# Blocks 1 to 15 turned by DVE's 32 by 32 transposes and SBUF-to-SBUF DMAs instead of TensorE's transposes

### What does this kernel compute?

```python
# x: 2 x 4096 x 192, weight_gen: 2 x 4096 x 8 x 7; two MLPs 192 -> 2048 -> 192, all float32
w = softmax(weight_gen, axis=-1)
out[b, s, h] = sum over k of w[b, s, h, k] * x_pad[b, s + k, h]     # 7 taps, 8 heads of 24
x = out.reshape(8192, 192)
h = x @ w_in1;  x = (h - tanh(h)) @ w_out1
h = x @ w_in2;  P = a0 + a1*h + a2*h*h + a3*h*h*h
Q = 1 + |b0|*|h| + |b1|*h*h
out = (P / (Q + 1e-6)) @ w_out2
```

### What was edited?

The turn of blocks 1 to 15 is taken off PE. DVE transposes the 32 by 32 squares of the mixed rows, four instructions for a block, in chunks 1 to 4 of the second half's first section (chunks 5 and 6 in pass 0). 32 DMAs on the SP queue, of 32 partitions and 512 bytes each, then carry the squares from `mixed_t` to `in_lo[0]` and, twice, to `mid_rest`, once all sixteen first up products of the pass are done. `input_high` moves from chunk 0 to chunk 4 of the second section, `input_low` from chunk 0 to chunk 5, both now with SBUF sources. Tokens stand in another order within a block, so the store of a block becomes four DMAs. Block 0 is still turned by PE, with its columns put in the new order by the splits. The last mixing addition writes `mix_sum`, and the taps' centring moves from chunk 4 to chunk 5.

```diff
...
+SQ = 32

...
     ROWS = TPB + LOOK
+    LANDED = 16 * (P // SQ) * (D + D1) // SQ
     MIX_STEPS = 2 * K - 1
...
-        mixed = sb("mixed", [P, TPB * D])
+        mixed_t = sb("mixed_t", [P, TPB * D])

...
-        turned, split1_hi, in1_ready = map(sem, ("turned", "split1_hi", "in1_ready"))
+        turned, in1_landed, split1_hi, in1_ready = map(
+            sem, ("turned", "in1_landed", "split1_hi", "in1_ready"))

...
                 eng.wait_ge(step, base + j)
-                wait(eng, turned, blk)
-                eng.tensor_tensor(mixed[:, own], total, product, ALU.add).then_inc(finished, 1)
+                eng.tensor_tensor(total, total, product, ALU.add).then_inc(finished, 1)
                 return
...
                 eng.wait_ge(block_in, block_loads(blk))
-                wait(eng, finished, blk)
+                wait(eng, turned, blk)
             if k >= 3:
...
                               ALU.subtract).then_inc(done or up_ready[i], 1)
...
+        def by_token(tile):
...
+            return tile.rearrange("p (a t i) -> p t a i", t=TPB, i=SQ)
...
                     sp.wait_ge(res_ready, n - 1)
-                    sp.dma_start(out_runs[:, bass.ds((n - 2) * (TPB * D), TPB * D)], res[:, :]).then_inc(stored, 16)
+                    for t in range(TPB):
+                        sp.dma_start(out_runs[:, bass.ds(((n - 2) * TPB + t) * D, D)].rearrange("(a i) d -> i a d", i=SQ),
+                                     res[t * SQ:(t + 1) * SQ, :].rearrange("i (a d) -> i a d", d=D)).then_inc(stored, 16)
                 if known(n, 0, NB - 2):
...
                     load(n + 2)
+                if known(n, 0, NB - 1):
+                    sp.wait_ge(turned, n + 2)
+                    sp.wait_ge(hid1_ready, (n + 1) * NC)
+                    for a_ in range(P // SQ):
+                        cols, rows = slice(a_ * P, (a_ + 1) * P), slice(a_ * SQ, (a_ + 1) * SQ)
+                        for b_ in range(D // SQ):
+                            squares = mixed_t[rows, b_ * P:(b_ + 1) * P]
+                            if b_ < P // SQ:
+                                sp.dma_start(in_lo[0][b_ * SQ:(b_ + 1) * SQ, cols].bitcast(F32),
+                                             squares).then_inc(in1_landed, 16)
+                            else:
+                                for first in (0, D1):
+                                    row = first + b_ * SQ - P
+                                    sp.dma_start(mid_rest[row:row + SQ, cols], squares).then_inc(in1_landed, 16)
...
             iterations(sp, body)
-            sp.wait_ge(stored, 16 * NB)
+            sp.wait_ge(stored, 16 * TPB * NB)
...
+            def input_high_0():
+                act.wait_ge(turned, 1)
+                nc.scalar.copy(by_token(in_hi[0][:, :]),
+                               hid[:, 2, :].rearrange("p (t a i) -> p t a i", t=TPB, i=SQ)).then_inc(split1_hi, 1)
+                nc.scalar.copy(by_token(in_tail[0][0:D1, :]),
+                               hid[0:D1, 3, :].rearrange("p (t a i) -> p t a i", t=TPB, i=SQ)).then_inc(split1_hi, 1)
...
             def input_high(blk):
-                act.wait_ge(turned, blk + 1)
-                nc.scalar.copy(in_hi[0][:, :], hid[:, 2, :]).then_inc(split1_hi, 1)
-                nc.scalar.copy(in_tail[0][0:D1, :], hid[0:D1, 3, :]).then_inc(split1_hi, 1)
+                act.wait_ge(in1_landed, blk * LANDED)
+                nc.scalar.copy(in_hi[0][:, :], in_lo[0][:, :].bitcast(F32)).then_inc(split1_hi, 1)
+                nc.scalar.copy(in_tail[0][:, :], mid_rest[:, :]).then_inc(split1_hi, 1)
...
                 nc.scalar.copy(up_hi[0][:, cols], raw_up[:, 0, cols]).then_inc(up_hi_ready[0], 1)
-            input_high(0)
+            input_high_0()
             act.wait_ge(raw_down_in, 16)
...
                                                  bias=slope[:, 0:1], scale=slope[:, 1:2]).then_inc(slope_ready, 1)
-                        if half == 1 and cc == 0 and has1(n + 1):
+                        if half == 1 and cc == 4 and has1(n + 1):
                             input_high(n + 1)
...
                                 act.wait_ge(g1_ready, n * NC + half * HALF + 3 + 2 * cc)
-                                if half == 1 and has1(n + 1):
-                                    act.wait_ge(in1_ready, n + 2)
                             elif 1 <= cc < HALF - 1 or last(n):
...
         def _(pe):
-            def turn(tile):
+            def turn_0():
                 for t in range(TPB):
-                    nc.tensor.transpose(hid[:, 2, t * P:(t + 1) * P], tile[:, t * D:t * D + P], ident[:, :])
+                    nc.tensor.transpose(hid[:, 2, t * P:(t + 1) * P], mix_sum[:, t * D:t * D + P], ident[:, :])
                 for t in range(TPB):
-                    mm = nc.tensor.transpose(hid[0:D1, 3, t * P:(t + 1) * P], tile[:, t * D + P:(t + 1) * D], ident[:, :])
+                    mm = nc.tensor.transpose(hid[0:D1, 3, t * P:(t + 1) * P],
+                                             mix_sum[:, t * D + P:(t + 1) * D], ident[:, :])
                 mm.then_inc(turned, 1)
...
             pe.wait_ge(share_ready, 1)
-            turn(mixed)
+            turn_0()
             pe.wait_ge(up_ready[0], 2)
...
                             up(1, c, hid[:, cc % 2, :], hid2_ready)
-                        if half == 1 and cc == 0 and has1(n + 1):
-                            pe.wait_ge(g1_ready, n * NC + HALF + 7)
-                            pe.wait_ge(mixed_ready, n + 2)
-                            turn(mixed)
                         if last(n) and half == 0 and cc < LAG2:
...
         def _(dve):
+            def input_low_0():
+                dve.wait_ge(split1_hi, 1)
+                nc.vector.tensor_tensor(by_token(in_lo[0][:, :]), hid[:, 2, :].rearrange("p (t a i) -> p t a i", t=TPB, i=SQ),
+                                        by_token(in_hi[0][:, :].bitcast(F32)), ALU.subtract)
+                dve.wait_ge(split1_hi, 2)
+                nc.vector.tensor_tensor(by_token(in_tail[0][D1:P, :]),
+                                        hid[0:D1, 3, :].rearrange("p (t a i) -> p t a i", t=TPB, i=SQ),
+                                        by_token(in_tail[0][0:D1, :].bitcast(F32)), ALU.subtract).then_inc(in1_ready, 1)
...
             def input_low(blk):
                 dve.wait_ge(split1_hi, 2 * blk + 1)
-                nc.vector.tensor_tensor(in_lo[0][:, :], hid[:, 2, :], in_hi[0][:, :].bitcast(F32), ALU.subtract)
+                nc.vector.tensor_tensor(in_lo[0][:, :], in_lo[0][:, :].bitcast(F32), in_hi[0][:, :].bitcast(F32),
+                                        ALU.subtract)
                 dve.wait_ge(split1_hi, 2 * blk + 2)
-                nc.vector.tensor_tensor(in_tail[0][D1:P, :], hid[0:D1, 3, :], in_tail[0][0:D1, :].bitcast(F32),
+                nc.vector.tensor_tensor(in_tail[0][D1:P, :], mid_rest[D1:P, :], in_tail[0][D1:P, :].bitcast(F32),
                                         ALU.subtract).then_inc(in1_ready, 1)
...
+            def squares(blk, t):
...
+                if t == 0:
+                    dve.wait_ge(mixed_ready, blk + 1)
+                    wait(dve, in1_landed, (blk - 1) * LANDED)
+                turning = nc.vector.transpose(mixed_t[:, :].rearrange("p (b t i) -> p t b i", t=TPB, i=SQ)[:, t, :, :],
+                                              mix_sum[:, t * D:(t + 1) * D].rearrange("p (b i) -> p b i", i=SQ))
+                if t == TPB - 1:
+                    turning.then_inc(turned, 1)
...
             weight_low(nc.vector, 0, raw_up, cols=FIRST_COLS)
-            input_low(0)
+            input_low_0()
             weight_tail_low(nc.vector, 0, raw_up, cols=REST_COLS, done=up_rest_ready, pieces=2)
...
                 dve.wait_ge(down2_done, (n - 1) * NC)
-                wait(dve, stored, 16 * (n - 2))
+                wait(dve, stored, 16 * TPB * (n - 2))
                 nc.vector.tensor_copy(res[:, :].rearrange("p (i t) -> p i t", i=2),
...
                             mix_step_of(nc.vector, 1, HALF + cc)
-                        if half == 1 and known(n, 0, NB - 2) and cc == (HALF - 1 if isinstance(n, int) and n == 0 else 4):
+                        if half == 1 and known(n, 0, NB - 1):
+                            if isinstance(n, int) and n == 0:
+                                pieces = {5: (0, 1), 6: (2, 3)}.get(cc, ())
+                            else:
+                                pieces = (cc - 1,) if 1 <= cc <= TPB else ()
+                            for t in pieces:
+                                squares(n + 1, t)
+                        if half == 1 and known(n, 0, NB - 2) and cc == (HALF - 1 if isinstance(n, int) and n == 0 else 5):
                             taps_centre(n + 2)
...
                                                            op0=ALU.add, op1=ALU.mult).then_inc(num_ready, 1)
-                        if half == 1 and cc == 0:
-                            if has1(n + 1):
```

(3 more changed lines are left out.)

### What does the profiler show before the change?

One profiled execution on the slowest core, in us unless ns is written; L12 is line 12 of the kernel. 1 busy time (PEld: TensorE's weight loads), 2 busy tenths in 40 slices (PEclk: granted clock), 3 DMA queues, 4 the chain that ended last, 5 costly groups with the idle time before them and its releaser, 6 DMA issues.

```text
span 1313.0 us, 20487 instructions
## 1 busy us (share of the span) xinstructions
PE 1259.5 (96%) x6016; PEld 1069.2 (81%) x6016; DVE 1157.2 (88%) x1770; ACT 1199.4 (91%) x1940; POOL 977.1 (74%) x712
## 2 busy tenths in 40 slices
PE   1989999999999999999999999999999999999987
PEld 1668888888888888888888888888888888888765
DVE  6989988889998888988888998888989888898798
ACT  2479999999999999999999999999999999999987
POOL 5688797877879777788877878887787978744533
PEclk9999999999999999999999999999999999999989
DMA  8311000000100101010010101001010010000000
GB/s 191 100 34 34 1 28 20 12 33 12 33 0 12 33 12 33 0 45 0 12 33 12 33 0 33 13 12 33 12 33 0 12 33 12 1 1 13 1 12 13
DMA packets 12256, 31.57 MB, mean 24 GB/s; under 512 B 1220, under 2 KB 7490, under 8 KB 11712
## 3 DMA queue, kind: packets, MB, share of 16 engines
q1 hardware_dynamic: 11936, 31.19, 7.8%
q10 hardware_dynamic: 288, 0.00, 0.0%
HBM read 24.89 MB, written 6.29 MB: 24 GB/s over the span
## 4 chain that ended last, share of the span: by engine, by line
PE 89%; DVE 7%; POOL 1%; issue 1%; DMA 1%; ACT 0%; SPq 0%; DVEq 0%; POOLq 0%
PE acc L437 24%; PE hid L410 9%; PE hid L411 9%; PE hid L412 9%; PE hid L413 8%; PE hid L414 8%; PE acc L419 4%; PE acc L418 4%; PE acc L422 4%; PE acc L420 4%; PE acc L421 4%; DVE work L577 1%; DVE work L663 1%; DVE work L564 1%; DVE hid L571 1%
## 5 line engine op out<-in xcount | busy, mean ns | idle before, releaser
L272 POOL TENSOR_TENSOR g_lo<-g,g_hi 128x512 fp32r<-128x512 f32 x256 | 335.9, 1336 | 172.3 <-ACT g_hi L317 171.0
L287 POOL TENSOR_TENSOR work<-work 128x512 f32<-128x512 f32 x256 | 332.7, 1300 | 140.2 <-ACT work L374 137.8
L437 PE MATMUL acc<-down,work 128*128 128x192 f32 x2048 | 378.8, 328 | 7.6 <-DVE work L577 7.6
L437 PEld LDWEIGHTS acc<-down,work 128*128 128x128 f32 x2048 | 343.5, 190 | 38.9 <-DVE work L577 20.9
L410 PE MATMUL hid<-in_hi,up_hi 128*128 128x512 f32 x512 | 239.2, 467 | 13.4 <-DVE g L613 5.0
L613 DVE TENSOR_TENSOR g<-hid,g 128x512 f32<-128x512 f32 x256 | 174.7, 689 | 58.5 <-ACT g L346 57.2
L659 DVE TENSOR_TENSOR work<-work,hid 128x512 f32<-128x512 f32 x256 | 174.6, 682 | 56.9 <-ACT work L370 55.3
L374 ACT ACTIVATE work<-work,slope 128x512 f32<-128x512 f32 x256 | 208.0, 812 | 0.0
L412 PE MATMUL hid<-in_hi,up_lo 128*128 128x512 f32 x512 | 203.7, 398 | 0.0
L411 PE MATMUL hid<-in_lo,up_hi 128*128 128x512 f32 x512 | 203.5, 398 | 0.0
L413 PE MATMUL hid<-in_tail,up_tail_hi 128*128 128x512 f32 x512 | 203.3, 397 | 0.0
(11 more groups left out here) (75 smaller groups left out, 2041.0 us busy)
## 6 DMA issues: line engine op xcount, KB each, us to landing
x_rows<-in_x SPq DMA_DIRECT2D x14, 960.0 KB
out<-res SPq DMA_DIRECT2D x16, 384.0 KB, 2.3
work<-in_moe_w_in SPq DMA_DIRECT2D x2, 1024.0 KB, 11.3
work<-in_moe_w_in SPq DMA_DIRECT2D x4, 512.0 KB, 14.2
taps<-in_weight_gen SPq DMA_DIRECT2D x16, 112.0 KB, 2.0
work<-in_moe_w_out SPq DMA_DIRECT2D x1, 1536.0 KB, 23.8
down<-in_moe_w_out SPq DMA_DIRECT2D x1, 1536.0 KB, 10.3
x_rows<-in_x SPq DMA_DIRECT2D x1, 768.0 KB
```

The costliest lines, as they stand in the source:

```text
L272: nc.gpsimd.tensor_tensor(g1_lo[:, cc, :], g1[:, cc % G_SLOTS, :], g1_hi[:, cc, :].bitcast(F32), ALU.subtract).then_inc(lo1_ready, 1)
L287: nc.gpsimd.tensor_tensor(quad[:, jj % W_SLOTS, :], quad[:, jj % W_SLOTS, :], lin[:, jj % A_SLOTS, :], ALU.mult).then_inc(q_ready, 1)
L437: mm = nc.tensor.matmul(acc2[:, t // 2, t % 2 * D:(t % 2 + 1) * D], acts[:, t * P:(t + 1) * P], down2[:, c, :], start=(c == 0 and t % 2 == ...
```

### How fast was the old version?

| | |
|---|---|
| median of 3 runs | 1312.39 us (1311.17 to 1314.13) |
| profiled execution | 1314.82 us, span 1313.0 us |
| PE busy | 1259.5 us, 96% |
| ACT busy | 1199.4 us, 91% |
| DVE busy | 1157.2 us, 88% |
| POOL busy | 977.1 us, 74% |
| share of the chain that ended last | PE 89%, DVE 7% |
| store of one block (`out<-res`, 384 KB), issue to landing | 2.3 us, median |
| one pass, 577 to 655 us | PE busy 78.00 of 78 us, ACT 74.64, DVE 69.27, POOL 62.39 |
| mean granted TensorE clock | 0.997 of full speed |

### What was expected?

PE was taken to bound steady passes, busy in all 78.00 us, with DVE level with it. 1312 + 14 (fourteen passes) + 5 (pass 0) + 1 (last store) = 1332 us, between 1312 and 1345.

### Did it help?

Run time went up by 10.4%.

The kernel after takes 1451.18 us (median of 4 runs, 1446.84 to 1451.43) against 1313.25 us for the kernel before in the same comparison: a ratio of 1.1044, 95% interval 1.1027 to 1.1061. The change makes it 10.4% slower. The profiled execution has a span of 1444.7 us, with PE busy in 89% of it (96% before), ACT in 84%, DVE in 83%, and a mean granted clock of 0.961 (0.997 before).

What follows compares the result with a forecast made beforehand.

Steps and rivals of the forecast that it cites:

- the place of the split: Second section, after chunk 5: input_low on DVE delays the step releasing PE by 1.0 to 1.2 us; about +1 us a pass.
- the step that let the DMAs land before anyone needed them: Steady passes: DMAs start near 596 us and land near 610 us, ahead of the split at 612 us.
- the duration of the low split: input_low on DVE: two instructions of 0.68 us each, moved from before an idle gap to after chunk 5.
- PE's clock: The prediction has no term for it; its sum adds only the passes, pass 0 and the last store.
- pass 0: Second section of pass 0: no second MLP to cover the DMAs, taken as +5 us once.
- The issue of the DMAs: DMAs issue at 0.36 us each: 32 take about 12 us, plus 2.3 us to land.
- PE's turn was not worth its time: PE saves eight transposes, 0.79 us, fifteen times, some 12 us if PE alone counted, then waits longer for DVE's step.

### Why was the prediction wrong?

The prediction forecast slower, at 1332 us between 1312 and 1345, for DVE's low split moved into a stretch without idle time: about 1 us a pass. The kernel took 1451 us, and a pass 8.3 us more. The direction was right, and the place of the split does cost about what was forecast, but it is a small part. What failed is the step that let the DMAs land before anyone needed them, so that the wait for them stood in the sum at nothing. Three other terms were too small or missing: the duration of the low split, PE's clock, and pass 0.

**The main cause: two late inputs in every steady pass, and PE's clock behind them.** A pass went from 77.9 to 86.2 us, the store of one block to the store of another twelve passes later. That is 99 us in those twelve passes alone, of the 132 us by which the two profiled executions differ; the rest is pass 0, about 17.7 us, and the other passes at the ends. In one pass PE waits 4.96 us behind the late DMAs and 1.68 us behind the low split, and between these waits its work takes 4.38 us (602.70 to 607.08 us) where the same matmuls took 2.63 us before (608.02 to 610.65 us). The two waits and the 1.75 us, less the 0.79 us of the turn, are 7.6 of the 8.3 us. Taking the two inputs away bears it out: with eight of the 32 DMAs left out, and then the low split on DVE as well, the time fell to 1404.3 and to 1338.4 us, that is by 113 of the 138 us, and of the 25 us left about 18 are pass 0.

**The issue of the DMAs was priced from the wrong row.** The prediction took 0.36 us an issue from loads from DRAM, 12 us for 32, and had them land 2 us ahead of the split. They issue every 0.63 us, 20 us for 32; ACT waited 4.6 us for the last of them, and PE 4.96 us behind DVE behind ACT. With the second copy of the tail squares left out, 24 DMAs instead of 32, the kernel took 1404.3 instead of 1451.2 us, and ACT's wait was gone from pass 3 on. Groups of four such DMAs added to the kernel before, each group on an empty queue, also took 0.51 to 0.59 us each, at 4 KB as at 16 KB, against 0.32 to 0.42 us from DRAM. So neither a backlog nor the bytes make the price, but the transfer from SBUF to SBUF, paid per DMA. The page named DMA: Bandwidth & Descriptors of the Trainium skill, in its section Anatomy of one DMA — SWDGE (gpsimd) path, gives a DMA issued from GpSimd a fixed cost of about 2 us and puts most of it in the completion, not in the setup. The 1.8 us from issue to landing here, of DMAs issued from the SP queue, are close to that. But a chain of 32 issues pays its issue time 32 times and the landing once.

**The low split was priced as work, and it was mostly a wait.** The prediction took 0.68 us for each of its two instructions. The first took that; the second took 2.21 us in the median, because both its sources now lie in SBUF and POOL was in a mixing addition. Cut to 8 columns, the same instruction took 0.16 us in pass 0, where no mixing addition ran beside it, and 1.74 us in the median, from just after the start of POOL's addition to its end. With the later mixing steps of POOL moved behind the section it took 0.69 us at full width. Before, the same subtractions read PSUM for one source and took 0.68 us, though POOL's instructions ran beside them (600.22 to 601.53 us, and again from 601.69 us). The Trainium skill says this on the page SBUF — State Buffer, section Who interferes with whom: "A DVE instruction with two SBUF inputs contends with a GpSimd instruction that reads SBUF". The section calls the port pair that the two share an exclusive lock, and says that the order of issue decides who blocks. The traces agree, in both directions: POOL's addition, begun 0.04 us after the first low split, took 2.31 us instead of 1.83 us.

**The clock was not in the sum at all.** PE idled 4.96 us, and was then granted 0.50 of its clock, the 1.2 GHz level; eight matmuls took 2.93 us instead of 1.46 us. With 24 DMAs it fell after a wait of 3.35 us (eight matmuls in 2.73 us), and with 24 DMAs and the mixing moved it did not fall after one of 1.80 us (1.57 us). These two kernels have nearly the same waits of PE in a pass, 3.6 and 3.5 us, but the second has them in shorter pieces, keeps the full clock, and its pass is 82.1 instead of 83.4 us.

**The costs hide each other.** Behind the late DMAs, the wait of PE for the low split is 1.68 us; with 24 DMAs it is 3.35 us. DVE takes the same 6.05 and 6.08 us from the one step that PE waits for to the next; PE's work between them takes 4.38 us at mostly the lower clock and 2.73 us at the full one, so what the clock loses after the first wait is taken out of the second. So the cuts do not add up singly: the low split on 8 columns gained 16 us with 32 DMAs and 21 us with 24. Leaving it out altogether with 24 DMAs gained 66 us, to 1338.4 us: PE's waits for that step of DVE fell from 58.6 to 19.0 us over the whole run, and the clock stayed at 1.00 in the steady passes.

**What was right: PE's turn was not worth its time.** The weight loads of PE waited 0.20 us for DVE in the second section before the change, and the prediction read from it that the 0.8 us saved there would come back as waits. PE's matmuls themselves did not wait there. With 24 DMAs and no low split at all, the weight loads wait 0.84 us for the same step, the matmuls 0.40 us and one chunk earlier 0.27 us, and a pass is 78.4 us, not shorter than the 77.9 us of before. Also of the predicted size is the price of the place alone, about 1 us a pass: with 24 DMAs and the split free of POOL, PE waited 1.80 us at that step, less the 0.8 us saved.

**Pass 0 was too cheap.** It has no second MLP to work on while the DMAs run: ACT waits 19.2 us for them and PE 18.3 us for the split, and the first store comes about 17.7 us later for it, where the prediction allowed 5 us. None of the runs shortened the DMAs of pass 0.

What stays open: how the 0.51 us of an SBUF-to-SBUF issue come about; what the kernel would take with fewer, larger DMAs, or with the low split kept off POOL's instructions without moving the collision elsewhere, neither of which was tried; and what makes the pass of 78.4 us, with late DMAs and low split gone, 1.3 us longer than the 77.1 us of before without the turn, of which 0.67 us are PE's waits for DVE. How much of the 8.3 us is the clock is read from rows and was not isolated.

### What carries over to other kernels?

Price a DMA by a row of the same kind, from SBUF to SBUF if that is what it is, and multiply by the count: 32 issues of 0.63 us were 20 us here, and 4 KB cost as much to issue as 16 KB. Where DVE and POOL both work at their limit, keep one source of a DVE instruction in PSUM, or look at what POOL does at that moment; moving the collision somewhere else moved it onto the next instruction. Before taking work off the busiest engine, look for the small wait that already stands in its rows: 0.20 us in the weight loads were a sign here that another engine was level with it.

### What was not expected of the hardware?

An SBUF-to-SBUF DMA of 32 partitions costs the SP queue 0.51 us an issue at the least and 0.59 us in the median, where the same shape from DRAM costs 0.32 and 0.42 us, and 128 partitions by 512 bytes cost no more (0.52 us). A DVE instruction on 8 columns took 1.74 us beside a POOL addition. DVE's transpose of 128 x 192 float32, in contrast, is cheap: 0.37 us in the median of 60.
